# Layer 2 in groups of 1024 tokens, with Strassen's seven products on two of its three depth chunks

**Profiler page.** How to read it: one execution, slowest core, us unless ns; L and a number is a source line. 1 busy time by engine, 2 the same in 40 slices (tenths; PEclk the granted TensorE clock), 3 DMA queues, 4 the chain that set the end, 5 groups by cost and what they waited for, 6 DMA issues and landing times.

```text
span 850.5 us, 13426 instructions
## 1 busy us (share of the span) xinstructions
PE 842.3 (99%) x5292; PEld 693.4 (82%) x5292; DVE 356.7 (42%) x648; ACT 308.6 (36%) x659; POOL 142.9 (17%) x141
## 2 busy tenths in 40 slices
PE   8999999999999999999999999999999999999998
PEld 6888977777877877888888888888888888888886
DVE  5766645545445444346234322522432342252221
ACT  3745433433434333234444323232332323233222
POOL 4615323224124220022333000000000000000000
PEclk8999999999999999999999999999999999999999
DMA  7823413213213210211220100000000000000000
GB/s 260 270 63 107 116 53 106 63 54 106 62 53 109 61 54 3 82 56 56 60 70 19 38 0 1 1 38 0 1 37 0 0 0 37 0 0 38 1 0 38
DMA packets 43286, 45.00 MB, mean 53 GB/s; under 512 B 3520, under 2 KB 37376, under 8 KB 43232
## 3 DMA queue, kind: packets, MB, share of 16 engines
q1 hardware_dynamic: 43136, 44.21, 16.6%
q10 hardware_dynamic: 96, 0.05, 0.0%
HBM read 38.35 MB, written 4.72 MB: 51 GB/s over the span
## 4 chain that ended last, share of the span: by engine, by line
PE 97%; DVE 1%; DMA 1%; SPq 0%; issue 0%; POOL 0%; ACT 0%; DVEq 0%; POOLq 0%
PE h_b L436 12%; PE h_b L437 11%; PE h_b L438 11%; PE h2y_b L436 9%; PE h2y_b L437 9%; PE h2y_b L438 9%; PE y_b L437 6%; PE y_b L436 6%; PE y_b L438 6%; PE at_b L399 3%; PE at_b L422 3%; PE at_b L438 3%; PE at_b L437 3%; PE at_b L436 3%; PE at_b L417 1%; PE at_b L430 1%
## 5 line engine op out<-in xcount | busy, mean ns | idle before, releaser
L436 PE MATMUL h_b<-xh,Wh 128*128 128x512 f32 (+1 forms) x354 | 134.2, 379 | 1.5 <-DVE Wl L925 1.4
L437 PE MATMUL h_b<-xl,Wh 128*128 128x512 f32 (+1 forms) x354 | 131.2, 370 | 0.0
L438 PE MATMUL h_b<-xh,Wl 128*128 128x512 f32 (+1 forms) x354 | 130.7, 369 | 0.0
L795 ACT CAST hh<-hB 128x512 fp32r<-128x512 f32 x72 | 44.7, 621 | 163.8 <-DVE hB L1066 161.3
L790 ACT ACTIVATE hA<-h_b 128x512 f32<-128x512 f32 x72 | 43.1, 598 | 124.9 <-PE h_b L438 124.8
L437 PE MATMUL y_b<-hl,Wh 128*128 128x512 f32 (+1 forms) x226 | 85.7, 379 | 0.0
L436 PE MATMUL y_b<-hh,Wh 128*128 128x512 f32 (+1 forms) x226 | 85.7, 379 | 0.0
L438 PE MATMUL y_b<-hh,Wl 128*128 128x512 f32 (+1 forms) x226 | 85.6, 379 | 0.0
L1066 DVE TENSOR_TENSOR hB<-h2y_b,hA 128x512 f32<-128x512 f32 x36 | 24.9, 692 | 137.7 <-PE h2y_b L438 137.7
L436 PEld LDWEIGHTS h_b<-xh,Wh 128*128 128x128 f32 x354 | 66.6, 188 | 14.8 <-issue 2.7
L438 PEld LDWEIGHTS h_b<-xh,Wl 128*128 128x128 f32 x354 | 66.6, 188 | 11.7
(11 more groups left out here) (161 smaller groups left out, 1550.4 us busy)
## 6 DMA issues: line engine op xcount, KB each, us to landing
kbuf<-in_kT SPq DMA_DIRECT2D x24, 256.0 KB, 3.5
rbuf<-in_rT SPq DMA_DIRECT2D x24, 256.0 KB, 3.8
knbuf<-in_k SPq DMA_DIRECT2D x24, 192.0 KB, 2.6
vbuf<-in_v SPq DMA_DIRECT2D x24, 192.0 KB, 3.8
x<-in_wA SPq DMA_DIRECT2D x6, 768.0 KB, 7.7
rnbuf<-in_r SPq DMA_DIRECT2D x22, 192.0 KB, 2.4
out_t<-xraw SPq DMA_DIRECT2D x5, 768.0 KB, 3.6
wst<-in_gv SPq DMA_DIRECT2D x6, 384.0 KB, 3.1
```

What stands on the lines that cost most here:

```text
L436: nc.tensor.matmul(bank[:, 0:n], hi, xhi, start=first, stop=False)
L437: nc.tensor.matmul(bank[:, 0:n], hi, xlo, start=False, stop=False)
L438: return nc.tensor.matmul(bank[:, 0:n], lo, xhi, start=False, stop=last)
L795: nc.scalar.copy(hh[:, f % 2, :], hB[:, f % 2, :]).then_inc(g_hi, 1)
```

**Starting point.**

| | before |
|---|---|
| time, median of 3 runs | 852.4 us (852.08 to 852.79) |
| span of the profiled execution | 850.5 us |
| PE busy | 842.3 us (99%), 5292 matmuls |
| PE weight loads (beside the matmuls) | 693.4 us (82%) |
| DVE busy | 356.7 us (42%) |
| ACT busy | 308.6 us (36%) |
| POOL busy | 142.9 us (17%) |
| share of PE in the chain that ended last | 97% |

**Reference program.**

```python
def _moe_ref(x, w1, w2, w3, w_out):          # d_ff 768
    h = np.maximum(np.maximum(x @ w1, x @ w2), x @ w3)
    return (h @ w_out).astype(np.float32)
...
def _moe2_ref(x, w_gate, w_val, w_out, rms_g):   # d_ff 1536: "layer 2"
    rms = np.sqrt(np.mean(x * x, axis=-1, keepdims=True) + 1e-06)
    xn = x / rms * rms_g
    g = xn @ w_gate
    silu = g * (1.0 / (1.0 + np.exp(-g)))
    val = xn @ w_val
    return (silu * val @ w_out).astype(np.float32)
```

**Patch.** Layer 2 runs in three groups of 1024 tokens, each two halves of 512, and 12 blocks f in a group: 36 units. In a unit, the gate and value blocks (two rows), chunks 0 and 1 of the depth (two columns) and the two halves of the tokens make a product of 2x2 by 2x2 blocks. Strassen's scheme gives it in seven block products (m1 to m7) in place of eight. Chunk 2 goes the plain way, in four block products (b31 for half 1, b32 for half 2, each with the gate weight "a13" and the value weight "a23"). So a unit has 11 block products of three matmuls for gate and value; before, the same work had 12. The output projection (`project2`, two halves of three block products) and the number of matmuls for the mean squares stay as they are.

What comes with it:

- the sums of weights (five 128x128 blocks for each f) are made by POOL and split by ACT and POOL, in every unit anew, since the weights of gate and value are loaded again for each group; the sums of tokens (five 512 token tiles for each group) are made by POOL;
- two PSUM banks, X and Y, take all products of a unit in turn; products that enter two results are copied to SBUF (m5 by ACT, m2 by DVE) and are added or subtracted by DVE and POOL;
- the six output banks of both halves are kept at once;
- the norm of token blocks 0 to 4 is begun in the last group of layer 1, one block for each f from 0 to 4 (POOL now adds the squares); block 5 is begun in unit 0. The normalised tokens overwrite `x2`, and the output is later copied into it and stored from there;
- the loops of layer 2 are unrolled on all engines.

The core of the diff (removed functions are in the listing above):

```diff
+MIXES = ("a11", "a22", "a13", "a23", "a5", "a1", "a2", "a7", "a6")
+ORDERS = [("m2", "b31", "m5", "b32", "m1", "m3", "m4", "m6", "m7")] + [("m5", "m2", "m3", "m4", "b32", "b31", "m1", "m6", "m7")] * 2
+PLAIN = {"m2": (0, 0), "m5": (1, 1), "b31": (2, 0), "b32": (2, 1)}
+SUMS = {"m1": ((0, 0), (1, 1)), "m3": ((0, 1), (1, 1)), "m4": ((1, 0), (0, 0)), "m6": ((0, 0), (0, 1)), "m7": ((1, 0), (1, 1))}
+def homes():
+    spots = [dict(zip(("m5", "m2", "m3", "m4", "b32", "b31", "m1", "m6", "m7"), range(9)))]
+    spare = [9, 10, 11]
+    for _ in range(1, NS):
+        old = spots[-1]
+        spots.append({"m5": spare[0], "m2": spare[1], "m3": spare[2], "m4": old["m5"], "b32": old["m2"], "b31": old["m3"],
+                      "m1": old["m4"], "m6": old["m1"], "m7": old["m6"]})
+        spare = [old["b32"], old["b31"], old["m7"]]
+    return spots
+SPOTS = homes()
+def made(s, name):
+    return len(MIXES) * s + ORDERS[s].index(name) + 1
...
+        X_b, Y_b = h01_b[:, 0], h01_b[:, 1]
+        acc = (y_b, (h2y_b[:, 0], at_b[:, 0], at_b[:, 1]))
+        ms_b = (at_b[:, 0], at_b[:, 1])
...
+            def sum_mixes(n):
+                pool.wait_ge(gv_loaded[n % 2], 16 * (n // 2 + 1))
+                wait(pool, gv_lo, n)
+                q = wst[:, n % 2, :]
+                nc.gpsimd.tensor_tensor(wsum[:, 0:KC * P], q[:, 0:KC * P], q[:, P:4 * P], ALU.add)
+                nc.gpsimd.tensor_tensor(wsum[:, KC * P:], q[:, 2 * P:4 * P], q[:, 0:2 * P], ALU.subtract).then_inc(gv_summed, 1)
+            def low_mixes(n):
+                pool.wait_ge(gv_hi, n + 1)
+                nc.gpsimd.tensor_tensor(first_four(Wl, n), raw_four(n), first_four(Wh, n).bitcast(F32), ALU.subtract)
+                pool.wait_ge(gv_sum_hi, n + 1)
+                pool.wait_ge(gv_summed, n + 1)
+                nc.gpsimd.tensor_tensor(mixed(Wl, n)[:, 4 * P:], wsum[:], mixed(Wh, n)[:, 4 * P:].bitcast(F32),
+                                        ALU.subtract).then_inc(gv_lo, 1)
+            def low_out(p):
+                pool.wait_ge(wo_hi, p + 1)
+                nc.gpsimd.tensor_tensor(out_pair(Wl, p), wos[:].rearrange("p (g c) -> p g c", g=2),
+                                        out_pair(Wh, p).bitcast(F32), ALU.subtract).then_inc(wo_lo, 1)
+            def sum_tokens(s, name):
+                n = summed(s, name)
+                (c, i), (d, j) = SUMS[name]
+                pool.wait_ge(normed, KC * 2 * (s + 1))
+                if n > 2:
+                    before = [(t, x) for t in range(NS) for x in ORDERS[t] if x in SUMS][n - 3]
+                    pool.wait_ge(mix_ready, made(*before))
+                nc.gpsimd.tensor_tensor(xt[:, (n - 1) % 2, :], x2[:, c, tokens(2 * s + i)], x2[:, d, tokens(2 * s + j)],
+                                        ALU.subtract if name in ("m3", "m4") else ALU.add).then_inc(xt_ready, 1)
...
+            for m in range(UNITS):
+                s, f = divmod(m, F2)
+                if m == 0:
+                    add_squares(5, 0)
+                    add_squares(5, 1)
+                pool.wait_ge(m3_taken, m + 1)
+                nc.gpsimd.tensor_tensor(sum22, sum22, m2_copy, ALU.subtract).then_inc(m32_ready, 1)
+                pool.wait_ge(m4_taken, m + 1)
+                nc.gpsimd.tensor_tensor(sum11[m % 2], sum11[m % 2], m5_copy, ALU.subtract).then_inc(m45_ready, 1)
+                if s + 1 < NS and f == F2 - 1:
+                    sum_tokens(s + 1, "m1")
+                if m + 2 < UNITS:
+                    low_mixes(m + 2)
+                if m + 3 < UNITS:
+                    sum_mixes(m + 3)
+                if s == 0 and f % 2 == 0 and f // 2 + 1 < F2 // 2:
+                    low_out(f // 2 + 1)
+                if s + 1 < NS:
+                    if f == F2 - 3:
+                        sum_tokens(s + 1, "m3")
+                    if f == F2 - 2:
+                        sum_tokens(s + 1, "m4")
+                    if f == F2 - 1:
+                        sum_tokens(s + 1, "m6")
+                        sum_tokens(s + 1, "m7")
...
-            def mean_square(g):
-                pe.wait_ge(ss_lo, g + 1)
-                nc.tensor.matmul(ms_b[:, 0:GT2], onesr[:], ssh[:], start=True, stop=False)
-                nc.tensor.matmul(ms_b[:, 0:GT2], onesr[:], ssl[:], start=False, stop=True).then_inc(ms_ready, 1)
+            def mean_square(b):
+                pe.wait_ge(ss_lo, b + 1)
+                wait(pe, sqrt_ready, b - 1)
+                nc.tensor.matmul(ms_b[b % 2], onesr[:], ssh[:], start=True, stop=False)
+                nc.tensor.matmul(ms_b[b % 2], onesr[:], ssl[:], start=False, stop=True).then_inc(ms_ready, 1)
...
-                    if f == 2 and g + 1 == NG:
-                        mean_square(0)
+                    if f > 0 and g + 1 == NG:
+                        mean_square(f - 1)
...
+            def strassen(m, bank, weight, name, first=False):
+                s, f = divmod(m, F2)
                 if f == 0:
...
+                    pe.wait_ge(mix_ready, made(s, name))
+                at, spot = MIXES.index(weight) * P, SPOTS[s][name]
+                hi, lo, xhi, xlo = mixed(Wh, m)[:, at:at + P], mixed(Wl, m)[:, at:at + P], spots_h[spot], spots_l[spot]
+                nc.tensor.matmul(bank, hi, xhi, start=first, stop=False, skip_group_check=True)
+                nc.tensor.matmul(bank, hi, xlo, start=False, stop=False, skip_group_check=True)
+                return nc.tensor.matmul(bank, lo, xhi, start=False, stop=True, skip_group_check=True)
+            def project2(m, half, d):
+                s, f = divmod(m, F2)
+                if d == 0:
+                    pe.wait_ge(prod_lo[half], m + 1)
+                    if s == 0 and f % 2 == 0:
+                        pe.wait_ge(wo_lo, f // 2 + 1)
+                if f == 0:
+                    if s > 0:
+                        pe.wait_ge(out_copied[half], KC * (s - 1) + d + 1)
+                    elif half == 0:
+                        pe.wait_ge(x2_copied, KC * NG)
+                    else:
+                        pe.wait_ge(sqrt_ready, 6)
+                o = out_at(f) + d * P
+                three(acc[half][d], Wh[:, o:o + P], Wl[:, o:o + P], hh[:, half, :], hl[:, half, :], f == 0, f == F2 - 1,
+                      GT2).then_inc(out_done[half], 1)
+            def unit(m):
+                pe.wait_ge(gv_lo, m + 1)
+                wait(pe, g1_taken, m)
+                strassen(m, X_b, "a5", "m5", first=True).then_inc(m5_ready, 1)
+                wait(pe, v2_ready, m)
+                strassen(m, Y_b, "a2", "m2", first=True).then_inc(m2_ready, 1)
+                if m == 0:
+                    project(NG - 1, F1 - 1)
+                else:
+                    project2(m - 1, 1, 0)
+                pe.wait_ge(m5_taken, m + 1)
+                strassen(m, X_b, "a11", "m3").then_inc(m3_ready, 1)
+                pe.wait_ge(m2_taken, m + 1)
+                strassen(m, Y_b, "a22", "m4").then_inc(m4_ready, 1)
+                if m > 0:
+                    project2(m - 1, 1, 1)
+                pe.wait_ge(m3_taken, m + 1)
+                strassen(m, X_b, "a13", "b32").then_inc(g2_ready, 1)
+                pe.wait_ge(m4_taken, m + 1)
+                strassen(m, Y_b, "a23", "b31").then_inc(v1_ready, 1)
+                if m > 0:
+                    project2(m - 1, 1, 2)
+                pe.wait_ge(silu2_ready, m + 1)
+                strassen(m, X_b, "a1", "m1", first=True).then_inc(m1_ready, 1)
+                pe.wait_ge(v1_taken, m + 1)
+                strassen(m, Y_b, "a6", "m6", first=True)
+                strassen(m, Y_b, "a23", "b32").then_inc(w_ready, 1)
+                if m == 0:
+                    mean_square(5)
+                else:
+                    project2(m - 1, 0, 0)
+                pe.wait_ge(m1_taken, m + 1)
+                strassen(m, X_b, "a7", "m7")
+                strassen(m, X_b, "a13", "b31").then_inc(g1_ready, 1)
+                if m > 0:
+                    project2(m - 1, 0, 1)
+                    project2(m - 1, 0, 2)
+            pe.wait_ge(h_copied, F1 * NG)
+            pe.wait_ge(max2, F1 * NG)
+            for m in range(UNITS):
+                unit(m)
+            for half in (1, 0):
                 for d in range(KC):
...
-                        mean_square(g + 1)
...
+                    project2(UNITS - 1, half, d)
...
+            def tail(f, part):
+                if part == "w1":
+                    if f >= 2:
+                        root(f - 2)
+                    if f >= 1:
+                        sum_high(f - 1)
+                    if f < 5:
+                        square(f, 0)
+                        square(f, 1)
+                    if f == 4:
+                        for name in ORDERS[0][:4]:
+                            high_tokens(0, name)
+                    if f == 5:
+                        for name in ORDERS[0][4:6]:
+                            high_tokens(0, name)
+                else:
+                    if f == 2:
```

(239 more changed lines are left out.)

321 lines of the change are left out of this document (126 added, 195 removed).

**Effect.** The edit cost 1.7% of the run time.

The change makes the kernel slower: 866.5 us (865.7 to 866.8), 1.0171 times the time before (95% interval 1.0155 to 1.0186). The span of the profiled execution rose from 850.5 to 863.9 us, although the 108 matmuls are gone.

A forecast was written before the change was run, and what follows sets the result against it. The prediction took PE to bound layer 2, so a removed matmul is removed time. It summed 852.4 - 24.4 (matmuls) + 4.8 (transition and end) = 832.8 us, between 828 and 842.

The forecast's parts named there:

- The term for the removed matmuls: Layer 2 on PE: 108 matmuls go over 36 units, each unit falling from 54 to 51, worth 24.4 us.
- the prices of DVE's operations: Layer 2 units: ten DVE operations of 512 tokens at 0.69 us, 6.9 us, plus up to 2 us norm or staging.
- no regular stall: Layer 2, reuse of banks X and Y: each wait has about 0.4 us to spare, so PE does not stall regularly.
- the transition into layer 2: Last layer 1 group and unit 0: 4 to 5 us on the path; with 0.3 us at the end, 4.8 us.
- strongest way to the other side: Layer 2: late bank takes stall each of 36 units 0.75 us, giving 27 us back, about 860 us; slower 0.07.

**Why the prediction was wrong.**

It said 832.8 us, with 0.91 for faster; 866.5 us were measured, outside its range of 828 to 842. Of the 33.7 us between them, 20.5 are stalls in the units of layer 2, which the prediction put at nothing, and 12.7 a transition that it put too low.

- **The term for the removed matmuls was right.** The seven products save 3 matmuls of 54 in each of 36 units (a unit is one block of the hidden width for 1024 tokens), forecast at 24.4 us. In the last group of 1024 tokens a unit lasts 11.56 us, exactly 51 matmuls at 0.2266 us.
- **The step that failed first: the prices of DVE's operations, and with them "no regular stall".** The prediction priced each DVE operation of 512 tokens at 0.69 us, from a trace in which POOL was idle in that stage (0.00 us in the stretch from 600 to 700 us), and then added some 7 us of POOL work to every unit without letting the two meet. In the changed kernel DVE operations with both tensor inputs in SBUF take 0.9 to 1.8 us on average, one with an input in PSUM still 0.69. DVE works through its operations in order: two normalisations that took 0.745 us each before take 3.48 us together, the next take of PSUM bank X or Y (the two that hold all products of a unit in turn) comes late, and PE waits. This is the main cause of the outcome: units 1 to 34 lose 20.5 us. With each of POOL's operations replaced by three fills, which read nothing (its results are left out) and keep it busy for 79 us of 100 in place of 76, the same units lose 3.6 us, DVE is back at 0.69 us and the kernel takes 850.6 us.
- **The slowed operations alone would fit into a unit.** The last group, in which DVE has no norm or token work beside its ten operations, keeps 11.56 us. The loss comes where that work is added: 9.0 us in the units within groups 0 and 1, and 11.5 us in the four units at the two boundaries of groups.
- **It is a lock and not a slower pace.** With DVE's norm work cut to 16 of 512 columns, a normalisation still took 1.28 us and ended with POOL's operation, while a reciprocal of 16 columns took 0.22 us. POOL pays as well: its subtraction of 512 columns takes 1.30 us when DVE is on PSUM, and 1.75 us behind a two-input operation of DVE.
- The Trainium skill states this as a rule: "SBUF — State Buffer", section "Who interferes with whom", says that a DVE instruction with two SBUF inputs contends with a GpSimd instruction that reads SBUF and not with one that only writes it. This case's traces agree on both sides: 0.9 to 1.8 us beside POOL operations that read, 0.68 to 0.74 us beside fills.
- The same page of the Trainium skill, section "SBUF: two separate sides", calls the shared ports an exclusive lock that is held for a whole instruction. The 1.28 us for 16 columns agree with that.
- **The second term that was off: the transition into layer 2, forecast at 4.8 us with the end, measured at 17.5 us.** The list of what would be dear there (reciprocals, squares, table loads, splits on ACT) was added up engine by engine. The loss is in the order across engines. Four weight operations of POOL, 5.8 us, stand ahead of the addition of squares for which ACT waits; behind ACT's square stand its copy for layer 1, DVE's maximum and DVE's reciprocal of 3.34 us, and PE waits 5.8 us in the end. With only the additions moved ahead, the kernel takes 861.1 us and PE's wait there is 0.5 us. The next wait, 5.1 us in unit 0, is for ACT's copy of m5 (the first product of the unit), which stands behind the last token sum of POOL. Either engine's work, made short, halves the loss: with POOL's operations cut to 16 columns the transition loses 8.5 us and the kernel takes 836.0 us; with DVE's norm and token work cut to 16 columns the transition loses 8.8 us. With two fills in place of each POOL operation it loses 15.5 us, with three 19.2 us, although POOL then reads nothing.
- **Part of the loss is the clock**, which the prediction left out. After waits of PE, starts of matmuls stood 0.43 us apart in place of 0.227 us, at 391, 418, 569 and 716 us; that adds about 6 us in all, and is contained in the terms above (about 3 of the 20.5 us). In this kernel it comes only behind waits.
- The prediction's strongest way to the other side, a regular stall of 0.75 us in each of 36 units and about 860 us, named late takes of the banks by an in-order engine behind a split or a POOL operation, and slower had a chance of 0.07. The late takes did come, but behind DVE's own slowed operations, and not regularly: they cost 0.3 us on average in the thirty units away from the boundaries, and nothing in the last ten of them. That its time lies near the measured one is in part luck, since 12.7 us of the miss lie in the transition.
- What stays open: how the 8.5 us that remain ahead of unit 1 with POOL nearly idle divide among DVE's reciprocals and ACT's squares and table loads, and how much of the 17.5 us is due to DVE's slowed operations. With DVE's norm work narrow the last group of layer 1 loses nothing (-0.2 us), so the reciprocals and normalisation have a share there; unit 0 was not taken apart.

**What to carry to other kernels.**

A duration read from a trace holds for the company that the operation had there: before work is given to an idle POOL, look which DVE operations have both tensor inputs in SBUF, price each at its own time plus a POOL operation, and look whether the order of DVE has room for that. An idle share is no measure of it: POOL went from idle to 76% of the stage and never was the engine that PE's waits were put down to in units 1 to 34. Where three in-order engines pass work around, ask for each wait what stands ahead of its releaser in that engine's queue, and put short operations that others wait for ahead of long ones with a late deadline.

**What the runs showed of the hardware that was not expected.**

- Two inputs in SBUF against one in PSUM decide whether POOL slows a DVE operation down: 1.01 us (mean) for the low part of a product against 0.69 us for a sum with a PSUM bank, both of 512 columns, in the same units.
- Fills by POOL do not slow DVE down at all: 0.683 us for the same low part where each POOL operation is replaced by three fills, and POOL is busy for 79 us of 100.
- After a wait of PE of 2.1 us the clock may fall or not. In the changed kernel PE waits 2.1 us, up to 567.3 us, and the stretch that follows ran at 0.72 of full speed:

```profile
566.00:572.00 6.00, 4.67 (x14) 3.71 (x15) 4.08 (x6) 3.67 (x7) 4.67 (x4) 0.72 0.15 58
```

  With POOL's additions of squares moved ahead of its weight operations in layer 1, the same wait of 2.1 us came at the same place in the order of work, and the clock stayed at 1.00 between 562 and 570 us. That is the 1.6 us by which each group boundary is shorter in that kernel (the last unit of a group and the first of the next take 14.80 and 12.45 us against 14.82 and 14.07, and 14.79 and 12.45 us against 15.28 and 13.57), and by the order of work it owes nothing to the moved additions, which end with layer 1. So 3.2 us of the gain of that kernel may be chance: its four executions took 860.0 to 862.6 us, at mean granted clocks of 0.994 down to 0.988.
- The two waits of 2.1 us that the profile puts down to "issue" are waits for DVE. PE's first matmul of unit 12 starts at 567.33 us, and the operation that takes the last product from its bank ends 0.11 us earlier, at 567.22 us (at unit 24 it is the same: 0.10 us):

```profile
566.54 0.68 DVE L1407 TENSOR_TENSOR hB<-h_b,hB 128x512 f32<-128x512 f32 x1
...
567.33 0.47 PE L737 MATMUL h_b<-xh,Wh 128*128 128x512 f32 x1 [2.10 <-issue]
```
